# Two of nine key tiles weighed by fp32 matmuls instead of fp16 parts

**Trace summary.** The page is one execution under the profiler, slowest core; times in us unless marked ns, Lnnn a source line. Parts: engine busy times, 40 slices in busy tenths (PEclk is TensorE's granted clock), DMA queues, the critical chain, the costliest instruction groups (busy, mean ns, idle before and its releaser), DMA issues.

```text
span 788.0 us, 21264 instructions
## 1 busy us (share of the span) xinstructions
PE 704.4 (89%) x7496; PEld 604.4 (77%) x7496; DVE 605.7 (77%) x1106; ACT 492.4 (62%) x892; POOL 433.8 (55%) x375
## 2 busy tenths in 40 slices
PE   3889898889999989999899899958899999999996
PEld 2568787877878878878788787857788888888885
DVE  5688988889889889898898998857756565655552
ACT  3388788877887888878878888754423222232321
POOL 2577978779788797797887977634010100100000
PEclk9999999999999999999999999987999999999998
DMA  4332233222432243223322322231110101001011
GB/s 150 90 106 64 77 88 108 81 60 75 113 82 75 60 105 105 60 75 92 103 75 60 101 64 47 47 108 48 62 27 15 27 13 27 21 19 27 13 27 27
DMA packets 41796, 51.68 MB, mean 66 GB/s; under 512 B 24672, under 2 KB 24672, under 8 KB 41760
## 3 DMA queue, kind: packets, MB, share of 16 engines
q1 hardware_dynamic: 41760, 51.18, 24.9%
HBM read 32.51 MB, written 4.72 MB: 47 GB/s over the span
## 4 chain that ended last, share of the span: by engine, by line
PE 58%; DVE 19%; issue 13%; DMA 4%; ACT 3%; SPq 2%; DVEq 1%; ACTq 0%; POOLq 0%; POOL 0%
PE h_ps L978 12%; PE y_ps L1099 11%; DVE chunk_max L675 9%; PE smax_ps L903 8%; PE st_ps L923 6%; PE st_ps L924 5%; DVE p_low L696 5%; PE pv_ps L946 4%; PE pv_ps L948 3%; PE pv_ps L947 3%; PE zt_ps L1079 2%; SPq L295 2%; DMA qT_low<-neg_max 1%; ACT qT_high L518 1%; PE tr_ps L883 1%
## 5 line engine op out<-in xcount | busy, mean ns | idle before, releaser
L675 DVE TENSOR_REDUCE chunk_max<-smax_ps 128x1 f32<-128x384 f32 (+1 forms) x480 | 248.1, 547 | 50.5 <-PE smax_ps L903 48.3
L531 ACT ACTIVATE p_high<-st_ps 128x576 f16<-128x576 f32 x288 | 190.8, 663 | 85.1 <-PE st_ps L924 82.0
L424 POOL TENSOR_TENSOR p_low<-p_pool,p_high 128x576 f16<-128x576 f32 x128 | 187.4, 1469 | 92.5 <-ACT p_pool L551 92.2
L903 PE MATMUL smax_ps<-kT_both,qT_high 128*128 128x384 f32 (+1 forms) x480 | 169.6, 386 | 28.6 <-DVE chunk_max L675 21.6
L923 PE MATMUL st_ps<-qT_high,kT_both 128*128 128x288 f32 x576 | 182.0, 327 | 4.9 <-DMA qT_low<-neg_max 3.6
L946 PE MATMUL pv_ps<-v_parts,p_high 128*128 128x65 f16 x1440 | 165.3, 196 | 16.5 <-DVE p_low L696 16.5
L696 DVE TENSOR_TENSOR p_low<-p_dve,p_high 128x576 f16<-128x576 f32 x160 | 173.1, 1083 | 3.6 <-ACT p_dve L551 3.6
L924 PE MATMUL st_ps<-qT_low,kT_one 128*128 128x288 f32 x576 | 164.8, 297 | 0.0
L946 PEld LDWEIGHTS pv_ps<-v_parts,p_high 128*128 128x128 f16 x1440 | 131.3, 99 | 41.8 <-DVE p_low L696 16.8
L947 PE MATMUL pv_ps<-v_parts,p_high 128*128 128x64 f16 x1440 | 162.8, 194 | 0.0
L948 PE MATMUL pv_ps<-v_parts,p_low 128*128 128x65 f16 x1440 | 161.9, 195 | 0.0
(11 more groups left out here) (84 smaller groups left out, 1153.3 us busy)
## 6 DMA issues: line engine op xcount, KB each, us to landing
k_raw<-in_k SPq DMA_DIRECT2D x32, 288.0 KB, 3.5
q_raw<-in_q SPq DMA_DIRECT2D x16, 576.0 KB, 4.0
v_raw<-in_v SPq DMA_DIRECT2D x32, 288.0 KB, 3.4
kT_one<-kT_both SPq DMA_DIRECT2D x32, 288.0 KB, 4.2
out<-y_sb SPq DMA_DIRECT2D x36, 128.0 KB, 2.3
qT_high<-qT_high SPq DMA_DIRECT2D x15, 288.0 KB, 3.1
qT_low<-neg_max SPq DMA_DIRECT2D x128, 0.5 KB, 2.0
w_in_raw<-in_w_in SPq DMA_DIRECT2D x1, 2048.0 KB, 7.8
```

Of the source, the lines that this page charges most:

```text
L424: nc.gpsimd.tensor_tensor(weights_of(p_low, r, t), p_pool[:, s, :], weights_of(p_high, r, t), ALU.subtract).then_inc(pool_low, 1)
L531: nc.scalar.activation(weights_of(p_high, r, t).rearrange("p (g c) -> p g c", g=2), scores_of(n, t), ACT.Exp, scale=SM_SCALE)
L675: nc.vector.reduce_max(chunk_max[0:rows, m.j % 2, j, c:c + 1], smax_ps[(NCH * QT * m.j + o) % 2][0:rows, 0:CW], AX.X).then_inc(smax_reduce ...
L903: nc.tensor.matmul(smax_ps[(NCH * QT * m.j + o) % 2][0:rows, 0:CW], qT_high[:, m.j % UH, j * P:j * P + rows], kT_both[:, m.j % 2, c * CW:( ...
```

**Starting point.**

- median of 3 runs: 788.64 us
- the profiled execution: 789.8 us, span 788.0 us
- busy in that span: PE / PEld: 704.4 us (89%) / 604.4 us (77%)
- DVE / ACT / POOL: 605.7 us (77%) / 492.4 us (62%) / 433.8 us (55%)
- granted TensorE clock, mean: 0.987 of full
- chain that ended last, by engine: PE 58%; DVE 19%; issue 13%; DMA 4%

**Task.**

```python
def _attn_ref(q, k, v):                       # each (4, 8, 1152, 64) fp32
    q_pool = q.reshape(B, H, S // 2, 2, D).mean(axis=3)
    scores = np.matmul(q_pool, k.transpose(0, 1, 3, 2)) / np.sqrt(D)
    attn = np.exp(scores - np.max(scores, axis=-1, keepdims=True))
    attn = attn / (np.sum(attn, axis=-1, keepdims=True) + 1e-09)
    return np.matmul(attn, v)

def _moe_ref(x, w_in, w_out, g_ln):           # x (2304, 512)
    h = x @ w_in                              # (2304, 1024)
    e = np.exp(h - np.max(h, axis=-1, keepdims=True))
    solu = h * e / (np.sum(e, axis=-1, keepdims=True) + 1e-09)
    ln = (solu - mean(solu)) / np.sqrt(var(solu) + 1e-06) * g_ln
    return ln @ w_out
```

**Modification.** Key tiles 2 and 6 are no longer split. ScalarE takes one fp32 exponential of each into a new buffer `p_whole`, VectorE's two subtractions for them go, and TensorE weighs each with one fp32 matmul per query tile on the unsplit, scaled values `v_scaled`, which now is double-buffered and carries a column of ones for the denominator. VectorE's ring of fp32 tiles shrinks from 4 to 3.

```diff
@@ -69,8 +69,10 @@
 
 
     POOL_LO = [1, 3, 4, 7]
-    DVE_LO = [t for t in range(KT) if t not in POOL_LO]
-    DRING, PRING = 4, 2
+    WHOLE_T = [2, 6]
+    DVE_LO = [t for t in range(KT) if t not in POOL_LO + WHOLE_T]
+    SPLIT_T = sorted(POOL_LO + DVE_LO)
+    DRING, PRING = 3, 2
     assert QT * 2 * HALF - HALF == SQ
 
     assert len(DVE_LO) * UH % DRING == len(POOL_LO) * UH % PRING == 0
@@ -120,7 +122,7 @@
         THEN_FREE = 4 * KT * P + UH * (SQ + QPAD)
 
         v_raw = sb("v_raw", [P, 2, KT, D], fp32, attn)
-        v_scaled = sb("v_scaled", [P, KT, D], fp32, attn)
+        v_scaled = sb("v_scaled", [P, 2, KT, XW], fp32, attn)
         v_parts = sb("v_parts", [P, 2, KT, VW + 1], fp16, attn)
         v_rowmax = sb("v_rowmax", [P, UH], bf16, attn)
         averaging = sb("averaging", [P, P], bf16, attn)
@@ -128,8 +130,9 @@
         v_scale = sb("v_scale", [P, UH], fp32, attn)
         chunk_max = sb("chunk_max", [P, 2, QT, NCH], fp32, attn)
         neg_max = sb("neg_max", [P, 2, QT], fp32, attn)
-        p_high = sb("p_high", [P, 2, KT * SQ + HALF], fp16, attn)
-        p_low = sb("p_low", [P, 2, KT * SQ + HALF], fp16, attn)
+        p_high = sb("p_high", [P, 2, len(SPLIT_T) * SQ + HALF], fp16, attn)
+        p_low = sb("p_low", [P, 2, len(SPLIT_T) * SQ + HALF], fp16, attn)
+        p_whole = sb("p_whole", [P, 2, len(WHOLE_T) * SQ + HALF], fp32, attn)
         p_dve = sb("p_dve", [P, DRING, SQ], fp32, attn)
         p_pool = sb("p_pool", [P, PRING, SQ], fp32, attn)
         denom = sb("denom", [P, QT], fp32, attn)
@@ -268,7 +271,8 @@
         x_view = x_all[:, :].rearrange("p (b h j d) -> p b h j d", b=B, h=H, j=QT)
 
         def weights_of(part, r, t):
-            return part[:, r, t * SQ:(t + 1) * SQ]
+            i = SPLIT_T.index(t)
+            return part[:, r, i * SQ:(i + 1) * SQ]
 
         block = keep.enter_context(nc.Block())
 
@@ -407,10 +411,10 @@
                 if m.within(2, HEADS):
                     pool.wait_ge(pv_done, m.count(lambda h: QT * (h - 1)))
                 pool.sem_inc(pool_pass, 1)
-                nc.gpsimd.tensor_scalar(v_scaled[:, :, :], v_raw[:, r], scale, 1.0, ALU.mult, ALU.mult)
+                nc.gpsimd.tensor_scalar(v_scaled[:, r, :, 0:D], v_raw[:, r], scale, 1.0, ALU.mult, ALU.mult)
                 nc.gpsimd.tensor_scalar(high, v_raw[:, r], scale, 1.0, ALU.mult, ALU.mult).then_inc(v_rounded, 1)
                 pool.wait_ge(v_rounded, m.count(lambda h: h + 1))
-                nc.gpsimd.tensor_tensor(low, v_scaled[:, :, :], high, ALU.subtract).then_inc(v_split, 1)
+                nc.gpsimd.tensor_tensor(low, v_scaled[:, r, :, 0:D], high, ALU.subtract).then_inc(v_split, 1)
 
             def low_part(n, e):
 
@@ -522,7 +526,7 @@
 
             def exp_high(n, t):
 
-                if not n.within(0, HEADS):
+                if not n.within(0, HEADS) or t in WHOLE_T:
                     return
                 r = n.j % 2
                 act.wait_ge(scored, n.count(lambda h: KT * h + t + 1))
@@ -535,7 +539,11 @@
 
                 if not n.within(0, HEADS):
                     return
-                if t in DVE_LO:
+                if t in WHOLE_T:
+                    i = WHOLE_T.index(t)
+                    p32 = p_whole[:, n.j % 2, i * SQ:(i + 1) * SQ]
+                    act.wait_ge(scored, n.count(lambda h: KT * h + t + 1))
+                elif t in DVE_LO:
                     d = DVE_LO.index(t)
                     slot = (len(DVE_LO) * n.j + d) % DRING
                     p32 = p_dve[:, slot, :]
@@ -658,7 +666,9 @@
 
             nc.vector.memset(qT_low[HALF:P, :, :].bitcast(fp32), SHIFT_PART)
             for part in (p_high, p_low):
-                nc.vector.memset(part[:, :, KT * SQ:KT * SQ + HALF], 0.0)
+                nc.vector.memset(part[:, :, len(SPLIT_T) * SQ:len(SPLIT_T) * SQ + HALF], 0.0)
+            nc.vector.memset(p_whole[:, :, len(WHOLE_T) * SQ:len(WHOLE_T) * SQ + HALF], 0.0)
+            nc.vector.memset(v_scaled[:, :, :, D:XW], 1.0)
             nc.vector.memset(averaging[:, :], 1.0 / P)
             nc.vector.memset(v_parts[:, :, :, VW - 1:VW], 1.0)
             nc.vector.memset(chunk_max[:, :, :, :], 0.0)
@@ -806,7 +816,6 @@
                 reduce_scores(n + 1, 12)
                 reduce_scores(n + 1, 13)
                 reduce_scores(n + 1, 14)
-                low_part(n, 2)
                 finish_max(n + 1)
                 reduce_scores(n + 2, 0)
                 begin_projections(n, 1)
@@ -815,7 +824,6 @@
                 reduce_scores(n + 2, 2)
                 reduce_scores(n + 2, 3)
                 begin_projections(n, 2)
-                low_part(n, 6)
                 reduce_scores(n + 2, 4)
                 begin_projections(n + 1, 0)
                 scale_of_v(n + 1)
@@ -942,7 +950,13 @@
                     pe.wait_ge(v_unscaled, 2)
                 sums = pv_ps[:, j * XW:(j + 1) * XW]
                 for t in range(c * CH, (c + 1) * CH):
-                    high, low = (p[:, r, t * SQ + j * P:t * SQ + (j + 1) * P] for p in (p_high, p_low))
+                    if t in WHOLE_T:
+                        first = WHOLE_T.index(t) * SQ + j * P
+                        last = nc.tensor.matmul(sums, p_whole[:, r, first:first + P], v_scaled[:, r, t, :],
+                                                start=False, stop=False)
+                        continue
+                    first = SPLIT_T.index(t) * SQ + j * P
+                    high, low = (p[:, r, first:first + P] for p in (p_high, p_low))
                     nc.tensor.matmul(sums, high, v_parts[:, r, t, D:VW], start=(t == 0), stop=False)
                     nc.tensor.matmul(sums[:, 0:D], high, v_parts[:, r, t, 0:D], start=False, stop=False)
                     last = nc.tensor.matmul(sums, low, v_parts[:, r, t, D:VW], start=False, stop=(t == KT - 1))
```

**Forecast.** TensorE was taken to bound each attention head: 14.53 - 0.93 + 10 x 0.25 = 16.1 us against 15.87 us, about 0.23 x 32 = 7 us longer. Forecast 796 us, range 765 to 835 us.

**Outcome.** Change in run time: +6.7%.

The changed kernel takes 842.34 us (840.41 to 844.72, 4 runs) against 789.29 us; the ratio is 1.0671, 95% interval 1.0635 to 1.0708. That is 53 us slower, above the forecast range of 765 to 835 us.

The account below looks back on a forecast made before the run.

Parts of the forecast that it names:

- VectorE's relief: Attention head: two VectorE subtractions of 1.12 us go, so VectorE falls from 14.30 to 12.05 us per head.
- The price of one fp32 matmul: Attention head, TensorE: each of ten new fp32 matmuls estimated at 0.25 us, between bounds of 0.099 and 0.4 us.
- TensorE's work: Attention head: TensorE's busy time goes from 14.53 us to 16.1 us.
- The sum: TensorE per attention head: 14.53 - 0.93 (thirty fp16 matmuls) + 10 x 0.25 (fp32 matmuls) = 16.1 us.
- TensorE alone sets the end, and VectorE's freed time lies off the path: Attention head: TensorE's 16.1 us exceeds today's 15.87 us, so VectorE's freed 2.2 us gains nothing; about 7 us longer.
- The rival: Attention head: fp32 matmul costs about 0.1 us, head takes 15.1 us, kernel 25 us less, 764 us; chance of faster 0.36.

**Why the prediction was wrong.**

**The main cause.** The change costs 53 us by two things beside the arithmetic. With tiles 2 and 8 left whole instead of 2 and 6, in a loop that is not fetched again, the kernel took 789.8 us, as much as before: the fp32 matmuls are then paid for by VectorE's relief. Of the loss, 34.4 us (824.2 to 789.8 us) went with a wait of TensorE, 0.6 to 1.1 us in every head between 100 and 500 us, for VectorE's subtraction of the last key tile (tile 8). Four heads got shorter by 4.14 us without it, and the wait itself had been 3.8 us of that. The other 18.1 us (842.3 to 824.2 us) are stops where TensorE's loop goes back to its start, and what follows them; they vanished when idle instructions ahead of the loop moved it to another place.

**The price of one fp32 matmul: right, with some luck.** It was put at 0.25 us, the middle between a bound of 0.1 us from an fp32 transpose and four times that; no row fixed it more closely. The trace shows 0.25 us for one, and on average 0.23 us (80 records in four heads, two for each matmul, take 9.18 us from start to next start). The Trainium skill (FP8 and Floating Point Precision, TensorE Precision Notes) says that true fp32 takes four passes through the array; the records show two matmuls for each, and they don't show what each does inside.

**TensorE's work: sized a little high.** The sum gave 16.1 us of TensorE's work for a head; the trace shows 15.3 to 15.4 us, 0.8 us more than the 14.5 us before. Thirty fp16 matmuls against ten fp32 ones should have added 1.4 to 1.6 us. Part of the difference is VectorE's relief: with the fp16 matmuls kept and only the two subtractions gone, TensorE's busy time fell from 14.53 to 14.17 us (56.68 us in four heads), so that the busy time of before probably held small waits. About 0.2 us a head is not accounted for.

**"TensorE alone sets the end, and VectorE's freed time lies off the path": the step that failed.** The sum let TensorE's waits fall to nothing. They did not: they were 1.34 us a head before and 1.7 us after. The waits for the maxima, for which TensorE and VectorE take turns, did shrink, from 3.3 us in four heads to 1.0 us, but 3.8 us of waits came, for the subtraction of the last tile, where those four heads had none before. TensorE can't begin to weigh the values before it, and has too little other work at that point. VectorE as a whole has 4 us free in a head, and yet this one instruction ends last. The average busy time, from which the forecast argued, can't show that. Where tile 8 was left whole instead of tile 6, the wait was gone and four heads took 64.09 us, 16.02 us a head against 16.1 us forecast. That the two agree is partly luck: the trace has 15.36 us of work and 0.67 us of waits, the sum 16.1 us of work and none.

**Where the wait came from.** VectorE's new order is not needed for it: with only TensorE's matmuls changed and all other engines as before, the kernel took 821.8 us and had the same wait in three of four heads. The fp32 matmuls are not needed either: the kernel before with idle instructions ahead of its loop (814.6 us) had 17 such waits, 11.8 us in all, between 100 and 500 us, and the change with fp16 matmuls kept (769.7 us) had 12, 7.9 us in all, against 2 and 0.9 us in the kernel before. What goes with the waits of 0.8 us and more between 100 and 500 us, in all these runs, is that GpSimd's subtraction for the values began before VectorE's last one (for two of them, right behind a stop of the loop, so early that the two did not overlap). The last subtraction took 0.75 us before; in the change, with its loop moved, it took 1.67 to 1.83 us, and GpSimd's subtraction for the values now began 0.03 to 0.20 us ahead of it instead of 0.07 to 0.10 us behind it. The Trainium skill (SBUF — State Buffer, Who interferes with whom) says that a VectorE instruction with two SBUF inputs contends with a GpSimd instruction that reads SBUF; the trace agrees: VectorE's subtraction takes 0.9 to 1.1 us longer when it starts second. What flips the order stays open: idle instructions ahead of the loop did it in some heads, relief on VectorE in others, the fp32 matmuls in most, and no run moved one of the two subtractions alone.

**The loop: not in the forecast at all.** At each of five boundaries TensorE stood still for 2.4 us, instruction packets moved all through the loop (49 between 100 and 500 us, 8 before), and after four of the five the clock was granted at 0.50 for some microseconds; the heads there took 20.2 to 23.3 us, and 17.9 us at the same places once the loop was moved. Neither the fp32 matmuls nor a larger program is to blame: the change has fewer TensorE instructions than before (7176 matmul records against 7496), and the kernel before got the same five stops, and 814.6 us, from idle instructions ahead of its loop. The Trainium skill (Runtime: NRT & Kernel Launch, Instruction fetch mechanics) says that instructions are fetched in blocks of 16 KiB and that a taken branch to a place that is not at hand forces a fetch before it goes on; the trace agrees on both: 41 packets of 0.67 MB in all, 16 KB each, in 320 us, and each stop lies between the starts of two packets. But the kernel before takes the same branches with no packet between 160 and 480 us, so nothing of the loop had to be fetched again there; the measurement decides. How many blocks a loop may touch before this begins was not measured.

**The direction and the other side.** Slower was forecast as the likeliest, at 0.57, and it came true, but for another reason than the sum's. The rival, a cheap fp32 matmul and 764 us, missed at its condition: a matmul of 0.1 us. Its time is near what the relief is worth with the price left out, 769.7 us. The forecast also gave about 843 us for a matmul of 0.4 us; that this is near the measured 842.3 us is chance, as a matmul took 0.23 us.

**What to carry to other kernels.**

A sum of busy times gives a head's time only if no single wait is left where the bottleneck engine has nothing else to do; look for the last producer ahead of each such point, and for an instruction of another engine that makes it longer when the two overlap, before counting an engine's slack as free. Leave out of the costly path what is produced last: with tile 8 left whole instead of tile 6 the kernel was 34 us faster. When a loop's program changes, even by becoming shorter, compare the instruction packets inside the loop and the "issue" waits at its boundaries; some idle instructions ahead of the loop tell a fetch from a cost of the work.

**What was not expected of the hardware.**

- A loop can change from never fetched again (no instruction packet between 160 and 480 us) to fetched in every round (41 to 43 packets) by a shift of its place alone. It cost 18.1 us in the changed kernel and about 18.7 us in the kernel before, where the new waits for the last subtraction are part of it.
- A stop of 2.4 us was followed by a granted clock of 0.50 where TensorE had run at 1.00; the head around 380 us took 23.32 us at a mean clock of 0.78, the one around 239 us had the same stop at a mean of 1.00 and took 20.20 us.
- A phase of 0.1 to 0.3 us between two engines, in two steps that pass no data to each other, went with whether one subtraction took 0.75 or 1.8 us: 0.75 us when VectorE was 0.07 us ahead, 1.79 us when GpSimd was, in neighbouring heads of one run.
